# The last chunk's gate: one convolution tap by ScalarE out of PSUM, four by VectorE, none by GpSimd

## The chip, the cores and the metric

One core of a Trainium2 chip runs the whole program. The metric is the device time of one execution in microseconds, given as the median of several runs. Beside the runs stands one profiled execution, from which all rows of the trace come.

## The reference

Attention (4 batches, 8 heads, 576 tokens, head size 64, with rotary positions), then a block of normalisation and two large products with a residual, then a gated block. The change touches the gated block alone, and of it only the part for the last 384 tokens:

```python
def _moe2_ref(x, w_val, conv_w, w_out):
    B, S, D = x.shape
    K = conv_w.shape[0]                                   # 5 taps
    xp = np.concatenate([np.zeros((B, K - 1, D), dtype=np.float32), x], axis=1)
    gate_pre = np.zeros((B, S, D), dtype=np.float32)
    for k in range(K):
        gate_pre += conv_w[k][None, None, :] * xp[:, k:k + S, :]
    gate = 1.0 / (1.0 + np.exp(-gate_pre))
    val = x @ w_val
    return (gate * val @ w_out).astype(np.float32)
```

Each feature's gate is a causal convolution over five tokens: four taps look back by 4 to 1 tokens, and the fifth (k = 4) takes the token itself, unshifted.

## The kernel before

After the attention the tokens are worked off in six chunks of 384 (CH), and the 512 features stand in four blocks of 128 partitions (KT = 4), with a chunk's tokens along the free dimension as two segments of 192. Products are made three times from split operands (hi times hi, lo times hi, hi times lo; lines L863 to L865, `products`). While one chunk's large products run, the gate of the chunk before is worked between them. For the last chunk nothing follows, so its gate stands by itself at the end of the program, in the order that the list `ENDING` writes out; each engine walks that list and does the steps that it has a handler for. No scheduler moves anything: an engine's order is that of the list, and semaphores do the rest.

The steps of the ending, with the engine that does them and the line in the profile, k being the block:

- **tail part**: ScalarE copies the finished rows of `ps_y[k]` (PSUM) to `x_hi` (L1058), VectorE makes the remainder `x_lo` (L1243).
- **tail keep**: ScalarE copies `ps_y[k]` into `x_t` in SBUF (L1063), in the order `KEPT` = 3, 0, 1, 2. GpSimd then copies four columns from one segment in front of the other, the halo (L690).
- **tail value**: TensorE multiplies by `w_val`, 48 matmuls into the four banks of `tail_bank` (`ps_ring` and `ps_h` in the rows).
- **tail conv**: the five taps of a block, accumulated in `gate[:, k]` (`spare` in the rows). VectorE does blocks 0, 1 and 2, one TENSOR_SCALAR for the first tap (L1255) and four SCALAR_TENSOR_TENSOR (L1258) that each wait for the one before. GpSimd does block 3 (`BY_POOL`) with nine TENSOR_TENSOR (L704, L707, L709), through a scratch in `x_tok`.
- **tail sigmoid**: ScalarE (L1070). **tail gated**: VectorE multiplies the value bank by the gate (L1264). **tail gated part**: ScalarE casts to `x_hi` (L1076), VectorE makes `x_lo` (L1268).
- **tail project**: TensorE, for each block in the order `ORDER` = 0, 1, 3, 2, adds 12 matmuls into the four banks `ps_y`; the first waits for all copies out of `ps_y`, each for its block's `x_lo`.
- **tail out**: ScalarE and VectorE copy `ps_y` in turn (L1081, L1274), the SP queue stores.

In the list, blocks 0 and 1 are convolved first, then gated and split, and only then VectorE convolves block 2, while the gate of block 3 comes from GpSimd.

Of the kernel before, what the change touches and what calls it, by code (L numbers as in the profile page):

```python
# [9 lines left out]
ALU = mybir.AluOpType  # L10
ACT = mybir.ActivationFunctionType
AX = mybir.AxisListType

P = 128
# [93 lines left out]
CH = 384  # L108
SEGS = 2
SEG = CH // SEGS  # L110
NT = CH // P
KT = DM // P
FT = FF // P
CONV = 5
HALO = CONV - 1
# [77 lines left out]
        FIRST_CHUNK.append(("slab", n + 1))  # L193


ORDER = (0, 1, 3, 2)
KEPT = (3, 0, 1, 2)
BY_POOL = 3
ENDING = [("tail part", k) for k in range(KT)] + [("tail keep", k) for k in KEPT] + [("tail value", k) for k in range(KT)]
ENDING += [("tail conv", BY_POOL), ("tail conv", 0), ("tail sigmoid", 0), ("tail conv", 1), ("tail sigmoid", 1)]  # L200
for k in (0, 1):
    ENDING += [("tail gated", k), ("tail gated part", k)]
ENDING += [("tail conv", 2), ("tail sigmoid", BY_POOL), ("tail sigmoid", 2), ("tail gated", BY_POOL), ("tail gated part", BY_POOL),
         ("tail gated", 2), ("tail gated part", 2)]
# [13 lines left out]
def program(nc, qk, v, cos, sin, ident, g_ln, w_ch1, w_ch2, w_val, conv_w, w_out, out):  # L218
    x_dram = nc.dram_tensor("x_scratch", [PAIRS * S, P], F32).ap()
    with ExitStack() as ctx:  # L220
        def sem(name):
            return ctx.enter_context(nc.semaphore(name))
# [8 lines left out]
        x_tok = sb("x_tok", [P, 2, DM])  # L231
# [3 lines left out]
        gate = spare[:, 0:KT * CH].rearrange("p (k n) -> p k n", k=KT)  # L235
        x_t = spare[:, KT * CH:].rearrange("p (k s n) -> p k s n", k=KT, s=SEGS)
# [3 lines left out]
        conv_sb = sb("conv_w", [P, KT, CONV])  # L240
        stats = sb("stats", [P, 2, 6])
# [57 lines left out]
        ps_y = [ctx.enter_context(nc.psum_tensor(f"ps_y{n}", [P, 512], F32)) for n in range(KT)]  # L299
# [90 lines left out]
        tail_pool_conv = sem("tail_pool_conv")  # L390
# [234 lines left out]
        def _(pool):  # L625
# [57 lines left out]
                inverse_deviation(0, t)  # L683
            def halo_last(c, k):

                if k == 3:
                    pool.wait_ge(conv_step, KT * CONV * c)
                    pool.tensor_copy(x_t[:, :, 0, 0:HALO], x_t[:, :, 1, SEG:]).then_inc(halo_ready, 1)
                pool.wait_ge(tail_kept, KEPT.index(k) + 1)
                pool.tensor_copy(x_t[:, k, 1, 0:HALO], x_t[:, k, 0, SEG:]).then_inc(tail_halo, 1)  # L690

            def conv_last(c, k):
                if k != BY_POOL:
                    return
                pool.wait_ge(out_stored, 16 * KT * c)
                pool.wait_ge(tail_halo, KEPT.index(k) + 1)
                pool.wait_ge(x_turned, LAST_TURN)
                out_ = gate[:, k, :].rearrange("p (s n) -> p s n", s=SEGS)
                term = x_tok[:, 0, 0:CH].rearrange("p (s n) -> p s n", s=SEGS)
                for w in range(CONV):  # L700
                    weight = conv_sb[:, k, w:w + 1].unsqueeze(2).broadcast_to([P, SEGS, SEG])
                    x = x_t[:, k, :, w:w + SEG]
                    if w == 0:
                        pool.tensor_tensor(out_, x, weight, ALU.mult).then_inc(tail_pool_conv, 1)  # L704
                    else:
                        pool.wait_ge(tail_pool_conv, 2 * w - 1)
                        pool.tensor_tensor(term, x, weight, ALU.mult).then_inc(tail_pool_conv, 1)  # L707
                        pool.wait_ge(tail_pool_conv, 2 * w)
                        pool.tensor_tensor(out_, out_, term, ALU.add).then_inc(tail_pool_conv, 1)  # L709

            run({"stats": inverse_deviation, "keep": halo, "tail keep": halo_last, "tail conv": conv_last})

        @block.tensor
        def _(pe):
# [215 lines left out]
                    last_one.then_inc(tail_values, 1)  # L930

            def project_last(c, n):
                k = ORDER[n]
                if n == 0:
                    pe.wait_ge(tail_kept, KT)
                pe.wait_ge(tail_gated_lo, n + 1)
                for d in range(KT):
                    last_one = products(ps_y[d][:, 0:CH], [w[:, k, :] for w in wo], d,
                                        x_hi[:, k, :], x_lo[:, k, :], n == 0, n == KT - 1)
                    if n == KT - 1:  # L940
                        last_one.then_inc(tail_projected, 1)
# [5 lines left out]
        def _(act):  # L947
# [112 lines left out]
            def keep_last(c, k):  # L1060
                act.wait_ge(tail_lo, k + 1)
                act.wait_ge(halo_ready, 2 * c + 1)
                act.copy(x_t[:, k, :, HALO:], ps_y[k][:, 0:CH].rearrange("p (s n) -> p s n", s=SEGS)).then_inc(tail_kept, 1)  # L1063

            def sigmoid_last(c, k):
                if k == BY_POOL:
                    act.wait_ge(tail_pool_conv, 2 * CONV - 1)
                else:
                    act.wait_ge(tail_conv, CONV * (k + 1))
                act.activation(gate[:, k, :], gate[:, k, :], ACT.Sigmoid).then_inc(tail_sigmoid, 1)  # L1070

            def part_gated_last(c, k):
                act.wait_ge(tail_gated, ORDER.index(k) + 1)
# [15 lines left out]
        def _(dve):  # L1089
# [153 lines left out]
                dve.tensor_tensor(x_lo[:, k, :], ps_y[k][:, 0:CH], x_hi[:, k, :].bitcast(F32), ALU.subtract).then_inc(tail_lo, 1)  # L1243

            def conv_last(c, k):
                if k == BY_POOL:
                    return
# [4 lines left out]
                for w in range(CONV):  # L1252
                    x = x_t[:, k, :, w:w + SEG]
                    if w == 0:
                        dve.tensor_scalar(out_, x, conv_sb[:, k, 0:1], None, ALU.mult).then_inc(tail_conv, 1)  # L1255
                    else:
                        dve.wait_ge(tail_conv, CONV * k + w)
                        dve.scalar_tensor_tensor(out=out_, in0=x, scalar=conv_sb[:, k, w:w + 1],  # L1258
                                                 in1=out_, op0=ALU.mult, op1=ALU.add).then_inc(tail_conv, 1)

            def gated_last(c, k):
                dve.wait_ge(tail_values, 1)
                dve.wait_ge(tail_sigmoid, ORDER.index(k) + 1)
                dve.tensor_tensor(gate[:, k, :], tail_bank[k][:, 0:CH], gate[:, k, :], ALU.mult).then_inc(tail_gated, 1)  # L1264

            def part_gated_last(c, k):
                dve.wait_ge(tail_gated_hi, ORDER.index(k) + 1)
# [44 lines left out]
```

## Time and profile before

| | before |
|---|---|
| median of 3 runs | 843.65 us (840.42 to 845.74) |
| span of the profiled execution | 839.9 us |
| share of the span: TensorE, weight loads, VectorE, ScalarE, GpSimd | 97%, 87%, 50%, 37%, 27% |
| mean granted TensorE clock | 0.988 |

The span runs from the first to the last instruction. A row of the timeline gives the start and the length in us, then engine, line and operation; several alike instructions in a row are merged into one with their count, and the idle time of the engine before them, with what ended it, stands in brackets. DVE is VectorE, ACT ScalarE, POOL GpSimd, PE TensorE. PEclk is the granted clock as a share of 2.4 GHz (0.50 is 1.2 GHz).

### The profile page before, as it was taken

The page shows a single profiled execution, that of the slowest core. Times are in us where ns is not written, and L with a number is a line of the kernel's source. Part 1 is how long each engine was busy: PE and PEld are TensorE (multiplying, and loading weights), DVE is VectorE, ACT ScalarE, POOL GpSimd, SP SyncE. Part 2 cuts the span into 40 slices and gives each one's busy share as a digit, 9 for nine tenths or more (in the row PEclk, how much of TensorE's full clock was granted, in tenths as well). Part 3 has the DMA queues.
Part 4 walks back from the last instruction along what each step waited for, and adds up shares of the span by engine and source line. Part 5 has one row for each costly group of instructions (what it writes and reads, how often), then busy time and mean ns, then how long its engine had stood idle before and what let it go on. Part 6 is the DMA issues. An engine that isn't in the chain of part 4 may idle for free.

```text
span 839.9 us, 13258 instructions
## 1 busy us (share of the span) xinstructions
PE 811.2 (97%) x5128; PEld 730.0 (87%) x5128; DVE 417.6 (50%) x767; ACT 312.0 (37%) x704; POOL 224.8 (27%) x154
## 2 busy tenths in 40 slices
PE   8999999998999989999999999999999999999995
PEld 4576777776776769999999999999999999999995
DVE  4666777787766764423541453045313622343236
ACT  3666667675665642313111311131123112311222
POOL 4967876968776100000000000000000000000022
PEclk9999999999999999999999999999999999999998
DMA  7689899989797353201001100120012000200001
GB/s 203 142 210 223 222 250 220 228 214 230 187 234 197 93 143 124 76 26 51 1 1 63 51 1 1 47 67 1 1 37 76 1 1 20 69 1 1 20 20 37
DMA packets 68781, 79.61 MB, mean 95 GB/s; under 512 B 12529, under 2 KB 52081, under 8 KB 68721
## 3 DMA queue, kind: packets, MB, share of 16 engines
q1 hardware_dynamic: 68288, 78.19, 35.9%
q8 instruction: 41, 0.67, 0.4%
q10 hardware_dynamic: 432, 0.59, 0.2%
q14 instruction: 20, 0.16, 0.1%
HBM read 43.66 MB, written 9.44 MB: 63 GB/s over the span
## 4 chain that ended last, share of the span: by engine, by line
PE 63%; SPq 11%; POOL 10%; DMA 10%; DVE 4%; issue 2%; ACT 0%; POOLq 0%; ACTq 0%; DVEq 0%
SPq L505 8%; PE ps_y L863 8%; PE ps_y L865 8%; PE ps_y L864 8%; PE ps_h L865 7%; PE ps_h L864 7%; PE ps_h L863 7%; DMA qk<-parts 4%; PE ps_ring L865 3%; PE ps_ring L864 3%; PE ps_ring L863 3%; POOL parts L646 3%; DMA swapped<-in_qk 3%; POOL parts L649 3%; DMA x_tok<-x_scratch 3%; PE ps_out L794 2%
## 5 line engine op out<-in xcount | busy, mean ns | idle before, releaser
L1202 DVE SCALAR_TENSOR_TENSOR h_lo<-ps_h,h_hi 128x384 fp32r<-128x384 f32 x96 | 53.5, 557 | 292.7 <-ACT h_hi L1017 292.7
L1017 ACT ACTIVATE h_hi<-ps_h 128x384 fp32r<-128x384 f32 x96 | 47.2, 492 | 320.7 <-PE ps_h L865 320.7
L966 ACT ACTIVATE probs<-ps_scores,neg_max 128x576 f32<-128x576 f32 (+1 forms) x160 | 118.2, 740 | 74.1 <-DVE neg_max L1117 73.5
L1117 DVE TENSOR_REDUCE neg_max<-ps_scores 128x1 f32<-128x576 f32 (+1 forms) x160 | 117.5, 749 | 51.5 <-PE ps_scores L755 41.7
L863 PE MATMUL ps_y<-h_hi,w_hi 128*128 128x384 f32 x384 | 130.4, 340 | 0.0
L863 PE MATMUL ps_h<-normed_hi,w_hi 128*128 128x384 f32 x384 | 128.9, 336 | 0.0
L865 PE MATMUL ps_y<-h_hi,w_lo 128*128 128x384 f32 x384 | 128.8, 335 | 0.0
L864 PE MATMUL ps_y<-h_lo,w_hi 128*128 128x384 f32 x384 | 128.7, 335 | 0.0
L865 PE MATMUL ps_h<-normed_hi,w_lo 128*128 128x384 f32 x384 | 128.4, 334 | 0.0
L864 PE MATMUL ps_h<-normed_lo,w_hi 128*128 128x384 f32 x384 | 128.3, 334 | 0.0
L659 POOL TENSOR_TENSOR rstd<-moments,eps 128x1 f32<-128x1 f32 x18 | 3.4, 191 | 410.3 <-DVE moments L1166 409.6
L754 PE MATMUL ps_scores<-qk 128*128 128x288 f32 x280 | 86.5, 328 | 8.2 <-DMA qk<-parts 7.7
L775 PE MATMUL ps_turn<-ident,probs 128*128 128x128 f32 (+1 forms) x640 | 89.4, 268 | 1.0 <-DVE pt L1126 1.0
L775 PEld LDWEIGHTS ps_turn<-ident,probs 128*128 128x128 f32 (+1 forms) x640 | 70.0, 142 | 12.6 <-ACT probs L966 6.6
L794 PE MATMUL ps_out<-pt,v_main 128*64 128x288 f32 x512 | 77.3, 424 | 0.8 <-DVE pt L1124 0.8
L755 PE MATMUL ps_scores<-qk 128*128 128x288 f32 x280 | 78.1, 297 | 0.0
L864 PEld LDWEIGHTS ps_y<-h_lo,w_hi 128*128 128x128 f32 x384 | 72.6, 189 | 0.0
L863 PEld LDWEIGHTS ps_y<-h_hi,w_hi 128*128 128x128 f32 x384 | 72.6, 189 | 0.0
L865 PEld LDWEIGHTS ps_y<-h_hi,w_lo 128*128 128x128 f32 x384 | 72.4, 188 | 0.0
L864 PEld LDWEIGHTS ps_h<-normed_lo,w_hi 128*128 128x128 f32 x384 | 72.1, 188 | 0.0
L863 PEld LDWEIGHTS ps_h<-normed_hi,w_hi 128*128 128x128 f32 x384 | 72.1, 188 | 0.0
L865 PEld LDWEIGHTS ps_h<-normed_hi,w_lo 128*128 128x128 f32 x384 | 72.1, 188 | 0.0
(142 smaller groups left out, 1294.8 us busy)
## 6 DMA issues: line engine op xcount, KB each, us to landing
raw<-in_qk SPq DMA_DIRECT2D x15, 576.0 KB, 5.6
swapped<-in_qk SPq DMA_DIRECT2D x60, 144.0 KB, 6.0
x_tok<-x_scratch SPq DMA_DIRECT2D x31, 256.0 KB, 3.0
qk<-parts SPq DMA_DIRECT2D x28, 256.0 KB, 4.4
spare<-in_w_ch SPq DMA_DIRECT2D x13, 512.0 KB, 4.2
qk<-parts SPq DMA_DIRECT2D x14, 432.0 KB, 4.5
qk<-parts SPq DMA_DIRECT2D x42, 144.0 KB, 4.3
out_dram<-spare SPq DMA_DIRECT2D x24, 192.0 KB, 1.9
```

What stands on the lines that cost most here:

```text
L505: sp.dma_start(to, part).then_inc(stacked[par], 16)
L754: pe.matmul(ps_scores[h][0:rows, c, 0:NC], lhs, stacked_qk[par][h][:, 1, cols], start=True, stop=False)
L755: last_one = pe.matmul(ps_scores[h][0:rows, c, 0:NC], lhs, stacked_qk[par][h][:, 2, cols], start=False, stop=True)
L775: last_one = pe.transpose(ps_turn[g][:, n * P:n * P + rows], p[0:rows, key:key + P], id_sb[0:rows, 0:rows])
L794: last_one = pe.matmul(ps_out[h * D:(h + 1) * D, 0:NC], lhs, pt[:, block_, cols], start=(n == 0), stop=(n == FULL))
L863: pe.matmul(out_, w_hi, hi, start=opens, stop=False)
L864: pe.matmul(out_, w_hi, lo, start=False, stop=False)
L865: return pe.matmul(out_, w_lo, hi, start=False, stop=closes)
L966: act.activation(p[0:rows, h, :].rearrange("p (c n) -> p c n", c=2), ps_scores[h][0:rows, :, 0:NC], ACT.Exp, bias=neg_max[0:rows, par, t, ...
L1017: act.activation(h_hi[:, f % 2, :], ps_h[f % 2][:, 0:CH], ACT.Relu).then_inc(h_hi_ready, 1)
L1117: dve.tensor_reduce(neg_max[0:rows, pair % 2, t, h:h + 1], ps_scores[h][0:rows, :, 0:NC], AX.XY, ALU.max, negate=True).then_inc(max_ready, 1)
L1202: dve.scalar_tensor_tensor(out=h_lo[:, f % 2, :], in0=ps_h[f % 2][:, 0:CH], scalar=0.0, in1=h_hi[:, f % 2, :].bitcast(F32), op0=ALU.max, o ...
```

## The change

The unshifted tap of each block is no longer made from `x_t`: behind each copy of `ps_y[k]` into `x_t`, ScalarE reads `ps_y[k]` a second time and writes it, scaled by the fifth weight of each partition, into `gate[:, k]`. VectorE adds the other four taps of all four blocks to it by SCALAR_TENSOR_TENSOR, each in place; the TENSOR_SCALAR of the first tap is gone. GpSimd keeps the halo copies and loses its nine operations. The blocks go in the order 0, 1, 2, 3 everywhere. In the list, blocks 0, 1 and 2 are convolved, then gated and split, and only then VectorE convolves block 3. TensorE's first projection now waits for the four taps, since these are the last readers of `ps_y`.

```diff
-ORDER = (0, 1, 3, 2)
-KEPT = (3, 0, 1, 2)
-BY_POOL = 3
-ENDING = [("tail part", k) for k in range(KT)] + [("tail keep", k) for k in KEPT] + [("tail value", k) for k in range(KT)]
-ENDING += [("tail conv", BY_POOL), ("tail conv", 0), ("tail sigmoid", 0), ("tail conv", 1), ("tail sigmoid", 1)]
-for k in (0, 1):
-    ENDING += [("tail gated", k), ("tail gated part", k)]
-ENDING += [("tail conv", 2), ("tail sigmoid", BY_POOL), ("tail sigmoid", 2), ("tail gated", BY_POOL), ("tail gated part", BY_POOL),
-         ("tail gated", 2), ("tail gated part", 2)]
+ENDING = [("tail part", k) for k in range(KT)] + [("tail keep", k) for k in range(KT)] + [("tail value", k) for k in range(KT)]
+ENDING += [("tail conv", 0), ("tail sigmoid", 0), ("tail conv", 1), ("tail sigmoid", 1), ("tail conv", 2), ("tail sigmoid", 2)]
+ENDING += [("tail gated", 0), ("tail gated part", 0), ("tail gated", 1), ("tail gated part", 1),
+           ("tail gated", 2), ("tail gated part", 2),
+           ("tail conv", 3), ("tail sigmoid", 3), ("tail gated", 3), ("tail gated part", 3)]
 ENDING += [("tail project", n) for n in range(KT)] + [("tail out", d) for d in range(KT)]
...
-                if k == 3:
+                if k == 0:
                     pool.wait_ge(conv_step, KT * CONV * c)
                     pool.tensor_copy(x_t[:, :, 0, 0:HALO], x_t[:, :, 1, SEG:]).then_inc(halo_ready, 1)
-                pool.wait_ge(tail_kept, KEPT.index(k) + 1)
+                pool.wait_ge(tail_kept, k + 1)
                 pool.tensor_copy(x_t[:, k, 1, 0:HALO], x_t[:, k, 0, SEG:]).then_inc(tail_halo, 1)
...
                 if n == 0:
-                    pe.wait_ge(tail_kept, KT)
+                    pe.wait_ge(tail_tap, KT)
...
                 act.copy(x_t[:, k, :, HALO:], ps_y[k][:, 0:CH].rearrange("p (s n) -> p s n", s=SEGS)).then_inc(tail_kept, 1)
 
+                if k == 0:
+                    act.wait_ge(out_stored, 16 * KT * c)
+                act.activation(gate[:, k, :], ps_y[k][:, 0:CH], ACT.Copy, scale=conv_sb[:, k, CONV - 1:CONV]).then_inc(tail_tap, 1)
+
             def sigmoid_last(c, k):
-                if k == BY_POOL:
-                    act.wait_ge(tail_pool_conv, 2 * CONV - 1)
-                else:
-                    act.wait_ge(tail_conv, CONV * (k + 1))
+                act.wait_ge(tail_conv, HALO * (k + 1))
...
             def conv_last(c, k):
-                if k == BY_POOL:
-                    return
-                if k == 0:
-                    dve.wait_ge(out_stored, 16 * KT * c)
-                dve.wait_ge(tail_halo, KEPT.index(k) + 1)
+                dve.wait_ge(tail_tap, k + 1)
+                dve.wait_ge(tail_halo, k + 1)
                 out_ = gate[:, k, :].rearrange("p (s n) -> p s n", s=SEGS)
-                for w in range(CONV):
-                    x = x_t[:, k, :, w:w + SEG]
-                    if w == 0:
-                        dve.tensor_scalar(out_, x, conv_sb[:, k, 0:1], None, ALU.mult).then_inc(tail_conv, 1)
-                    else:
-                        dve.wait_ge(tail_conv, CONV * k + w)
-                        dve.scalar_tensor_tensor(out=out_, in0=x, scalar=conv_sb[:, k, w:w + 1],
-                                                 in1=out_, op0=ALU.mult, op1=ALU.add).then_inc(tail_conv, 1)
+                for w in range(HALO):
+                    if w:
+                        dve.wait_ge(tail_conv, HALO * k + w)
+                    dve.scalar_tensor_tensor(out=out_, in0=x_t[:, k, :, w:w + SEG], scalar=conv_sb[:, k, w:w + 1],
+                                             in1=out_, op0=ALU.mult, op1=ALU.add).then_inc(tail_conv, 1)
```

GpSimd's `conv_last` is gone altogether, and the other places put `k` where `ORDER.index(k)` or `ORDER[n]` stood.

On VectorE, from the first convolution of the last chunk to its last split, the rows before are these (`spare` is the gate, and each x4 are the taps of one block):

```order
L1255 TENSOR_SCALAR spare<-spare,conv_w 128x384 [waits tail_halo,out_stored]
L1258 SCALAR_TENSOR_TENSOR spare<-spare,conv_w 128x384 [waits tail_conv] x4
L1255 TENSOR_SCALAR spare<-spare,conv_w 128x384 [waits tail_halo]
L1258 SCALAR_TENSOR_TENSOR spare<-spare,conv_w 128x384 [waits tail_conv] x4
L1264 TENSOR_TENSOR spare<-ps_ring0,spare 128x384 [waits tail_sigmoid,tail_values]
L1268 TENSOR_TENSOR x_lo<-spare,x_hi 128x384 [waits tail_gated_hi]
L1264 TENSOR_TENSOR spare<-ps_ring1,spare 128x384 [waits tail_sigmoid,tail_values]
L1268 TENSOR_TENSOR x_lo<-spare,x_hi 128x384 [waits tail_gated_hi]
L1255 TENSOR_SCALAR spare<-spare,conv_w 128x384 [waits tail_halo]
L1258 SCALAR_TENSOR_TENSOR spare<-spare,conv_w 128x384 [waits tail_conv] x4
L1264 TENSOR_TENSOR spare<-ps_h1,spare 128x384 [waits tail_sigmoid,tail_values]
L1268 TENSOR_TENSOR x_lo<-spare,x_hi 128x384 [waits tail_gated_hi]
```

Behind them one more pair L1264 and L1268 gates and splits block 2. In the changed kernel the same place on VectorE begins with three blocks and goes on so:

```order
L1230 SCALAR_TENSOR_TENSOR spare<-spare,conv_w 128x384 [waits tail_halo,tail_tap]
L1230 SCALAR_TENSOR_TENSOR spare<-spare,conv_w 128x384 [waits tail_conv] x3
...
L1236 TENSOR_TENSOR spare<-ps_ring0,spare 128x384 [waits tail_sigmoid,tail_values]
L1240 TENSOR_TENSOR x_lo<-spare,x_hi 128x384 [waits tail_gated_hi]
L1236 TENSOR_TENSOR spare<-ps_ring1,spare 128x384 [waits tail_sigmoid,tail_values]
L1240 TENSOR_TENSOR x_lo<-spare,x_hi 128x384 [waits tail_gated_hi]
L1236 TENSOR_TENSOR spare<-ps_h0,spare 128x384 [waits tail_sigmoid,tail_values]
L1240 TENSOR_TENSOR x_lo<-spare,x_hi 128x384 [waits tail_gated_hi]
L1230 SCALAR_TENSOR_TENSOR spare<-spare,conv_w 128x384 [waits tail_halo,tail_tap]
L1230 SCALAR_TENSOR_TENSOR spare<-spare,conv_w 128x384 [waits tail_conv] x3
L1236 TENSOR_TENSOR spare<-ps_h1,spare 128x384 [waits tail_sigmoid,tail_values]
L1240 TENSOR_TENSOR x_lo<-spare,x_hi 128x384 [waits tail_gated_hi]
```

Before the first gating VectorE now has 12 operations in place of 10, and behind the gating of three blocks it has a fourth convolution whose gating waits for it alone.

On ScalarE, behind the last cast of `tail part`, the changed kernel has a copy and a tap for each block:

```order
L1035 CAST x_hi<-ps_y3 128x384 [waits tail_rows]
L1040 COPY spare<-ps_y0 128x2x192 [waits halo_ready,tail_lo]
L1044 ACTIVATE spare<-ps_y0,conv_w 128x384 [waits out_stored]
L1040 COPY spare<-ps_y1 128x2x192 [waits halo_ready,tail_lo]
L1044 ACTIVATE spare<-ps_y1,conv_w 128x384
L1040 COPY spare<-ps_y2 128x2x192 [waits halo_ready,tail_lo]
L1044 ACTIVATE spare<-ps_y2,conv_w 128x384
L1040 COPY spare<-ps_y3 128x2x192 [waits halo_ready,tail_lo]
L1044 ACTIVATE spare<-ps_y3,conv_w 128x384
```

The four taps stand between the copies, the first copy is that of block 0, which waits for the first `x_lo` where the one of block 3 waited for the last, and no load of an activation table stands among them.

## Rows read from the trace of the kernel before

**Rows 1.** The page: span, and busy time by engine.

```profile
span 839.9 us, 13258 instructions
PE 811.2 (97%) x5128; PEld 730.0 (87%) x5128; DVE 417.6 (50%) x767; ACT 312.0 (37%) x704; POOL 224.8 (27%) x154
```

**Rows 2.** Timeline of TensorE at the end: start, length, line, instruction.

```profile
819.79 0.34 PE L865 MATMUL ps_h<-x_hi,wv_lo 128*128 128x384 f32 x1
...
826.13 0.66 PE L863 MATMUL ps_y<-x_hi,wo_hi 128*128 128x384 f32 x1 [6.00 <-DVE x_lo L1268]
...
832.20 0.44 PE L863 MATMUL ps_y<-x_hi,wo_hi 128*128 128x384 f32 x1 [0.21 <-DVE x_lo L1268]
...
834.41 0.33 PE L863 MATMUL ps_y<-x_hi,wo_hi 128*128 128x384 f32 x1
...
836.32 0.34 PE L865 MATMUL ps_y<-x_hi,wo_lo 128*128 128x384 f32 x1
```

**Rows 3.** Timeline of VectorE in the ending.

```profile
810.80 2.12 DVE L1243 TENSOR_TENSOR x_lo<-ps_y,x_hi 128x384 fp32r<-128x384 f32 x4 [2.03 <-ACT x_hi L1058]
814.16 0.42 DVE L1255 TENSOR_SCALAR spare<-spare,conv_w 128x384 f32<-128x384 f32 x1 [1.25 <-POOL spare L690]
...
824.30 0.55 DVE L1264 TENSOR_TENSOR spare<-ps_ring,spare 128x384 f32<-128x384 f32 x1
825.43 0.56 DVE L1268 TENSOR_TENSOR x_lo<-spare,x_hi 128x384 fp32r<-128x384 f32 x1 [0.58 <-ACT x_hi L1076]
...
827.50 0.41 DVE L1255 TENSOR_SCALAR spare<-spare,conv_w 128x384 f32<-128x384 f32 x1
827.95 2.58 DVE L1258 SCALAR_TENSOR_TENSOR spare<-spare,conv_w 128x384 f32<-128x384 f32 x4
830.45 0.55 DVE L1264 TENSOR_TENSOR spare<-ps_h,spare 128x384 f32<-128x384 f32 x1
831.58 0.56 DVE L1268 TENSOR_TENSOR x_lo<-spare,x_hi 128x384 fp32r<-128x384 f32 x1 [0.58 <-ACT x_hi L1076]
```

**Rows 4.** Timeline of GpSimd: halo copies, and its last convolution step.

```profile
814.26 0.57 POOL L690 COPY spare<-spare 128x4 f32<-128x4 f32 x2 [0.20 <-ACT spare L1063]
...
824.04 1.20 POOL L709 TENSOR_TENSOR spare<-spare,x_tok 128x384 f32<-128x384 f32 x1
```

**Rows 5.** Groups by form, 814 to 824.4: VectorE's taps (busy us, mean ns).

```profile
L1258 DVE SCALAR_TENSOR_TENSOR spare<-spare,conv_w 128x384 f32<-128x384 f32 x8 | 8.6, 1076 | 0.3
```

**Rows 6.** Chain of waits: first taps of block 0 (start, us, what).

```profile
814.62 0.63 DVE spare L1258
...
815.28 1.08 DVE spare L1258
```

**Rows 7.** Groups by form, whole span, of VectorE and ScalarE.

```profile
L1223 DVE SCALAR_TENSOR_TENSOR spare<-spare,conv_w 128x384 f32<-128x384 f32 x80 | 49.5, 619 | 2.8
...
L1052 ACT CAST w_hi<-spare 128x1024 fp32r<-128x1024 f32 x8 | 8.3, 1041 | 0.7 <-PE ps_turn L809 0.7
...
L989 ACT ACTIVATE w_hi<-spare,g_ln 128x1024 fp32r<-128x1024 f32 x5 | 5.8, 1152 | 0.0
```

**Rows 8.** Timeline of ScalarE in the ending.

```profile
810.28 2.04 ACT L1058 CAST x_hi<-ps_y 128x384 fp32r<-128x384 f32 x4 [2.11 <-PE ps_y L865]
812.95 1.63 ACT L1063 COPY spare<-ps_y 128x384 f32<-128x384 f32 x4 [0.62 <-DVE x_lo L1243]
...
830.57 0.53 ACT L1070 ACTIVATE spare<-spare 128x384 f32<-128x384 f32 x1 [3.15 <-DVE spare L1258]
```

**Rows 9.** Windows: length, then PE, PEld, DVE, ACT, POOL busy; PEclk; DMA.

```profile
822.00:822.50 0.50, 0.00 (x0) 0.00 (x0) 0.47 (x2) 0.00 (x0) 0.50 (x1) 0.93 0.00 0
...
829.00:829.50 0.50, 0.50 (x4) 0.50 (x3) 0.47 (x2) 0.00 (x0) 0.00 (x0) 0.74 0.00 0
```

**Rows 10.** Waits of TensorE from 80 to 90: total, times, longest.

```profile
PE ps_scores L754 <- DMA qk<-parts: 1.4, 1, 1.4
```

**Rows 11.** Window behind that wait, columns as in rows 9.

```profile
85.00:86.00 1.00, 1.00 (x7) 0.59 (x8) 1.00 (x3) 0.69 (x2) 1.00 (x1) 0.58 0.96 214
```

More of the change, by code:

```diff
@@ L389, in program @@
         tail_conv = sem("tail_conv")
-        tail_pool_conv = sem("tail_pool_conv")
+        tail_tap = sem("tail_tap")
         tail_sigmoid = sem("tail_sigmoid")
@@ L684, in halo_last @@
             def halo_last(c, k):
-                if k == 3:
+                if k == 0:
                     pool.wait_ge(conv_step, KT * CONV * c)
                     pool.tensor_copy(x_t[:, :, 0, 0:HALO], x_t[:, :, 1, SEG:]).then_inc(halo_ready, 1)
-                pool.wait_ge(tail_kept, KEPT.index(k) + 1)
+                pool.wait_ge(tail_kept, k + 1)
                 pool.tensor_copy(x_t[:, k, 1, 0:HALO], x_t[:, k, 0, SEG:]).then_inc(tail_halo, 1)
-            def conv_last(c, k):
-                if k != BY_POOL:
-                    return
[L695 to L699, printed above, removed]
-                for w in range(CONV):
-                    weight = conv_sb[:, k, w:w + 1].unsqueeze(2).broadcast_to([P, SEGS, SEG])
-                    x = x_t[:, k, :, w:w + SEG]
-                    if w == 0:
-                        pool.tensor_tensor(out_, x, weight, ALU.mult).then_inc(tail_pool_conv, 1)
-                    else:
[L706 to L711, printed above, removed]
+            run({"stats": inverse_deviation, "keep": halo, "tail keep": halo_last})
         @block.tensor
@@ L932, in project_last @@
             def project_last(c, n):
-                k = ORDER[n]
+                k = n
                 if n == 0:
-                    pe.wait_ge(tail_kept, KT)
+                    pe.wait_ge(tail_tap, KT)
                 pe.wait_ge(tail_gated_lo, n + 1)
@@ L1063, in keep_last @@
                 act.copy(x_t[:, k, :, HALO:], ps_y[k][:, 0:CH].rearrange("p (s n) -> p s n", s=SEGS)).then_inc(tail_kept, 1)
+                if k == 0:
+                    act.wait_ge(out_stored, 16 * KT * c)
+                act.activation(gate[:, k, :], ps_y[k][:, 0:CH], ACT.Copy, scale=conv_sb[:, k, CONV - 1:CONV]).then_inc(tail_tap, 1)
             def sigmoid_last(c, k):
[L1066 to L1069 removed]
+                act.wait_ge(tail_conv, HALO * (k + 1))
                 act.activation(gate[:, k, :], gate[:, k, :], ACT.Sigmoid).then_inc(tail_sigmoid, 1)
             def part_gated_last(c, k):
[L1073 removed]
+                act.wait_ge(tail_gated, k + 1)
                 if k == 0:
@@ L1245, in conv_last @@
             def conv_last(c, k):
-                if k == BY_POOL:
-                    return
-                if k == 0:
-                    dve.wait_ge(out_stored, 16 * KT * c)
-                dve.wait_ge(tail_halo, KEPT.index(k) + 1)
-                out_ = gate[:, k, :].rearrange("p (s n) -> p s n", s=SEGS)
-                for w in range(CONV):
-                    x = x_t[:, k, :, w:w + SEG]
-                    if w == 0:
-                        dve.tensor_scalar(out_, x, conv_sb[:, k, 0:1], None, ALU.mult).then_inc(tail_conv, 1)
-                    else:
-                        dve.wait_ge(tail_conv, CONV * k + w)
-                        dve.scalar_tensor_tensor(out=out_, in0=x, scalar=conv_sb[:, k, w:w + 1],
-                                                 in1=out_, op0=ALU.mult, op1=ALU.add).then_inc(tail_conv, 1)
+                dve.wait_ge(tail_tap, k + 1)
+                dve.wait_ge(tail_halo, k + 1)
+                out_ = gate[:, k, :].rearrange("p (s n) -> p s n", s=SEGS)
+                for w in range(HALO):
[3 more added lines that the diff above has]
+                                             in1=out_, op0=ALU.mult, op1=ALU.add).then_inc(tail_conv, 1)
             def gated_last(c, k):
                 dve.wait_ge(tail_values, 1)
-                dve.wait_ge(tail_sigmoid, ORDER.index(k) + 1)
+                dve.wait_ge(tail_sigmoid, k + 1)
                 dve.tensor_tensor(gate[:, k, :], tail_bank[k][:, 0:CH], gate[:, k, :], ALU.mult).then_inc(tail_gated, 1)
             def part_gated_last(c, k):
-                dve.wait_ge(tail_gated_hi, ORDER.index(k) + 1)
+                dve.wait_ge(tail_gated_hi, k + 1)
                 dve.tensor_tensor(x_lo[:, k, :], gate[:, k, :], x_hi[:, k, :].bitcast(F32),
```

## The prediction

> **What bounds the kernel now.** I read the page first: TensorE is busy for 97% of the span [rows 1], so over most of the program only fewer matmuls would help, and the change removes none. What it can win lies where TensorE waits. The timeline of TensorE shows that place: its last value product ends at 820.13 (819.79 and 0.34), and the first projection starts at 826.13, after 6.00 us of idle time that VectorE's `x_lo` ended; the third group of projections waits 0.21 us more, at 832.20, again for `x_lo` [rows 2]. From there 24 matmuls run without a gap to 836.66 (836.32 and 0.34), and the copies and stores behind them are not touched. So the end is set by when VectorE hands over splits, and the path runs through it: convolution of blocks 0 and 1 from 814.16 until the first gating at 824.30, two blocks of gating until 827.50, convolution of block 2 until 830.53, gating and split, done at 832.14 [rows 3].
>
> Where is VectorE slow on that path? Ten operations take 10.14 us from 814.16 to 824.30. Eight of them are SCALAR_TENSOR_TENSOR with a mean of 1076 ns [rows 5]. The same instruction of the same shape takes 619 ns in the 80 cases of the earlier chunks [rows 7], and the last block, with GpSimd silent since 825.24 [rows 4], takes 2.58 us for four [rows 3]. Within the slow stretch the first one takes 0.63 us and the second 1.08 [rows 6]: what came between is GpSimd's own convolution. I read this as VectorE losing 0.457 us (1076 less 619) on each tap while GpSimd computes.
>
> **The change, step by step.** All times are against the profiled execution, whose span of 839.9 lies 3.75 below the median of 843.65; I take the difference of the ends off the median.
>
> *Start of the convolutions.* ScalarE's casts end at 812.32 (810.28 and 2.04), and a copy out of PSUM takes 0.41 of its queue (four in 1.63) [rows 8]. The first copy may now start behind the casts, since it waits for the first `x_lo` and not for the last, which ends at 812.92 [rows 3]. The tap, scaled out of PSUM by a weight per partition, is not in the trace. It can't be cheaper than the copy, 0.41, and I bound it above by the scaled operation on 1024 columns, 1.15; the same size without a scale takes 1.04 [rows 7], so the scale adds 0.11 and I take 0.52, near the copy, because the shape is the copy's. The first tap is done at 812.32 + 0.41 + 0.52 = 813.25. ScalarE's sigmoid follows VectorE by 0.04 us (830.53 to 830.57 [rows 3, 8]); with the same the other way VectorE starts at 813.29, and the 0.87 saved against 814.16 lies on the path. It could not start before 812.92 (0.37 earlier), and with the dear tap it starts 0.63 later. The other taps are hidden: the fourth is done by 812.32 + 4 x 0.93 = 816.04, and block 3 is wanted at 825.6, the projection later than 822. The wait for the stores, now ScalarE's, was VectorE's before, where a halo copy ended last [rows 3]. The halo copies stay; two take 0.57 [rows 4], and the tap beside them still took 0.63 [rows 6], so I price them at nothing. If they held VectorE up throughout, three would cost about 0.6.
>
> *Three blocks in front of the first gating.* Four taps and the next operation are 2.50 us apart when GpSimd is silent (827.95 to 830.45 [rows 3]). Three blocks: 7.50. The first gating starts at 820.79, where it was 824.30: 3.51 earlier, 0.87 from the start and 2.64 from twelve fast operations in place of ten slow ones. The value products end at 820.13 [rows 2], so they do not hold it, by 0.66.
>
> *The tap on ScalarE rather than VectorE.* A fifth operation per block on VectorE costs 0.45 (827.50 to 827.95 [rows 3]); ScalarE has idle time there. The Trainium skill, "ScalarE: Activation LUTs", section "Rules for kernel authors", says to multiply on VectorE and not on ScalarE. By that rule the four taps would stand on VectorE, 1.8 us on the path, and the gain would be about 2.0 in place of the sum below. The trace agrees that the operation is shorter there (0.41 against the 0.52 I take), but VectorE sets the end and ScalarE does not.
>
> *Gating of three blocks.* Two blocks took 3.20 (824.30 to 827.50), so one takes 1.60 and three 4.80: block 3's convolution starts at 825.59. The first `x_lo` starts 1.13 behind its gating and takes 0.56 [rows 3]: done at 822.48, and TensorE starts 0.14 behind, at 822.62 (825.99 to 826.13 [rows 2, 3]).
>
> *Block 3, now alone and exposed.* Before, GpSimd had made this gate aside, and it was gated while the sigmoid of block 2 ran. Now four taps (2.58, to 828.17), sigmoid (0.04 and 0.53, to 828.74 [rows 8]), gating from 828.78, split 1.13 later and 0.56 long: done at 830.47 [rows 3]. This is what eats into the win of the other place: 832.14 less 830.47 is 1.67. But only 12 matmuls are left behind it, not 24.
>
> *TensorE.* Its last group starts 0.06 behind, at 830.53 (832.14 to 832.20). A group takes 2.25 from 834.41 to 836.66; the one behind a wait took 2.21 to the next one's start where 12 at the usual 0.174 take 2.08, so a wait costs 0.13 more [rows 2]. End: 830.53 + 0.13 + 2.25 = 832.91, against 836.66: **3.75 us earlier**. Are the three groups before done by then? 36 matmuls take 6.25, with the 0.13 from 822.62 to 829.00. In the kernel before, the granted clock fell from 2.4 to 1.2 GHz about 822.4, 2.3 us into the idle time, and came back about 829.25 [rows 9], so TensorE worked at the low level for 3.12 us after its restart and lost half of that, 1.56. With the same loss it is done at 830.56, just when the last split comes. So the clock costs 0.03 at most there; its cover is the wait for block 3.
>
> **Sum.** 843.65 - 3.75 = 839.9 us. With the bounds of the tap and of the halo copies the gain is 3.1 to 4.1, 839.5 to 840.5.
>
> **The rivals.**
>
> *The low clock meets the last group.* If the clock does not fall in the first wait, TensorE is done at 829.00 and waits 1.5 us before the last group. A wait of 1.4 us by the 85th microsecond [rows 10] was followed by a fall to 0.58 of the full clock, well after work had begun again [rows 11]. All twelve matmuls at 1.2 GHz would add 12 x 0.174 = 2.1: 842.0. Against it: the first wait of 2.5 us is about as long as the idle time that brought the fall before, and after that fall no wait is left. The Trainium skill, "TensorE: Matmul & The Clock Gate", section "HAM oscillation", says that waits between groups of products make each group start cold; by that, this is the result. The trace agrees for one wait each in [rows 9, 11]. Chance 0.12.
>
> *VectorE is slow for another reason than GpSimd, as long as TensorE streams.* Then taps take 1.08 until 820.13, about six of them, and 2.9 of the gain goes: 842.8. Against it stand the 80 taps of 619 ns, which ran beside streaming matmuls [rows 7]. Chance 0.06.
>
> *Slower than before.* The taps stay at 1.08 to the end because of what they read, not of what runs beside. Sixteen times 0.457 is 7.3: 3.6 slower, 847.2. It decides from 0.23 a tap (3.75 by 16), that is from a mean of 0.85. For it: every slow tap read this `x_t` in the ending. Against it: so did the four that took 2.58 [rows 3]. Chance 0.04.
>
> That nothing changes in the order is excluded by the rows of the changed program: GpSimd's nine operations are gone, and the taps stand where the text says.
>
> **How the numbers follow.** The forecast has 0.78, the rivals 0.12, 0.06 and 0.04. Its time is 839.9. The runs of before lie from 3.2 below to 2.1 above their median; a median of some runs after will scatter by part of that, which is more than the bounds of the sum. I take some 2.5 below 839.5 and as much above 840.5; that takes in the first two rivals and leaves the slower one out: 837.0 to 843.0. A measurement of this kernel tells about 1%, 8.4 us, from no change; no case reaches that on either side. So "within 1%" holds nearly everything, 0.94, and 0.03 stays on each side for what no case names.
>
> **What would show it.** In the profile after: taps with a mean near 0.62 us; the first tap of ScalarE 0.5 to 0.65 long, the first convolution near 813.3; first gating near 820.8, TensorE idle about 2.5 us there, its first projection near 822.6; the last split near 830.5, 12 matmuls behind it, end 3.7 earlier. The forecast falls if the taps stay above 0.85, if a table load stands before the taps, if the value products end later than 820.8, or if the last twelve matmuls run at half the clock.

## The result, and the profile after

| | before | after |
|---|---|---|
| median (22 runs each, same chip) | 844.18 us (839.96 to 849.65) | **839.83 us** (835.79 to 844.29) |
| ratio, with its 95% interval | | **0.9949** [0.9932, 0.9966] |
| span of the profiled execution | 839.9 | 835.7 |
| busy time of GpSimd | 224.8 [rows 1] | 215.7 |

The kernel became 4.35 us faster by the medians, 2.9 to 5.7 by the interval; 839.9 and a gain of 3.75 were forecast. The page, and after it the timelines of ScalarE, VectorE and TensorE in the ending (start, length, line, instruction; in brackets the idle time and what ended it):

```profile
span 835.7 us, 13256 instructions
...
PE 808.4 (97%) x5128; PEld 727.5 (87%) x5128; DVE 416.3 (50%) x768; ACT 314.0 (38%) x708; POOL 215.7 (26%) x145
```

```profile
810.12 2.04 ACT L1035 CAST x_hi<-ps_y 128x384 fp32r<-128x384 f32 x4 [2.11 <-PE ps_y L842]
...
812.42 0.60 ACT L1044 ACTIVATE spare<-ps_y,conv_w 128x384 f32<-128x384 f32 x1
...
827.96 0.53 ACT L1048 ACTIVATE spare<-spare 128x384 f32<-128x384 f32 x1 [3.12 <-DVE spare L1230]
```

```profile
813.06 7.57 DVE L1230 SCALAR_TENSOR_TENSOR spare<-spare,conv_w 128x384 f32<-128x384 f32 x12 [0.30 <-ACT spare L1044]
...
820.54 0.55 DVE L1236 TENSOR_TENSOR spare<-ps_ring,spare 128x384 f32<-128x384 f32 x1
...
825.35 2.58 DVE L1230 SCALAR_TENSOR_TENSOR spare<-spare,conv_w 128x384 f32<-128x384 f32 x4
...
829.73 0.56 DVE L1240 TENSOR_TENSOR x_lo<-spare,x_hi 128x384 fp32r<-128x384 f32 x1 [0.58 <-ACT x_hi L1054]
```

```profile
822.37 0.53 PE L840 MATMUL ps_y<-x_hi,wo_hi 128*128 128x384 f32 x1 [2.41 <-DVE x_lo L1240]
...
830.34 0.44 PE L840 MATMUL ps_y<-x_hi,wo_hi 128*128 128x384 f32 x1
...
832.37 0.34 PE L842 MATMUL ps_y<-x_hi,wo_lo 128*128 128x384 f32 x1
```

Twelve taps now follow each other in 7.57 us, where ten slow operations took 10.14 [rows 3]. TensorE waits 2.41 us instead of 6.00 [rows 2] and ends at 832.71 (832.37 and 0.34) instead of 836.66.

In what follows the **ending** of a trace is the time from the first cast of the tail part on ScalarE to the end of the last matmul. Before: 810.28 [rows 8] to 836.66 [rows 2], 26.38 us. After: 810.12 to 832.71, 22.59. The ending is **3.79 us shorter**; 3.75 was forecast for it. Of the 4.2 us between the two spans 0.16 lies in front of the first cast and about 0.25 behind the last matmul. The endings are the finer measure here: in the ten profiles below the first cast starts anywhere from 806.6 to 817.1, by work that no edit touches, and that is larger than most of what is asked; two profiles of the same kernel (after, and once more below) agree in their endings to 0.01. Every other ending is that of one execution. Where an experiment differs from after by about 2 us or less, the intervals of the medians overlap, and the difference rests on the endings.

### The profile page after: what moved, and what is told of

Its sections match the earlier page's. It is cut to its first block, busy times and chain, and to the rows that moved or that the text cites. A ratio compares the mean times of both kernels' runs of the same rounds, so it can differ in the third digit from the quotient of the medians.

```text
span 835.7 us, 13256 instructions
## 1 busy us (share of the span) xinstructions
PE 808.4 (97%) x5128; PEld 727.5 (87%) x5128; DVE 416.3 (50%) x768; ACT 314.0 (38%) x708; POOL 215.7 (26%) x145
## 4 chain that ended last, share of the span: by engine, by line
PE 69%; POOL 9%; DMA 9%; SPq 8%; DVE 3%; issue 2%; ACT 0%; ACTq 0%; DVEq 0%; POOLq 0%
PE ps_y L840 8%; PE ps_y L841 8%; PE ps_y L842 8%; PE ps_h L842 7%; PE ps_h L841 7%; PE ps_h L840 7%; SPq L501 5%; DMA swapped<-in_qk 4%; PE ps_ring L842 3%; PE ps_ring L841 3%; PE ps_ring L840 3%; PE ps_out L771 3%; DMA qk<-parts 3%; DMA x_tok<-x_scratch 2%; POOL parts L645 2%; PE ps_turn L752 2%
```

## The experiments

The theory is the prediction's: GpSimd's own convolution made VectorE's taps slow, its end took that away, and ScalarE's tap keeps a fifth operation off VectorE. The rivals: the taps were slow for another reason, or the order of the blocks and the place of the tap brought the gain.

### Before, with GpSimd silent

```diff
 def conv_last(c, k):            # GpSimd
-    if k != BY_POOL:
-        return
+    return
 def sigmoid_last(c, k):         # ScalarE
     if k == BY_POOL:
-        act.wait_ge(tail_pool_conv, 2 * CONV - 1)
+        act.wait_ge(out_stored, 16 * KT * c)
```

> The kernel before without GpSimd's nine operations: block 3's gate is left out (its sigmoid takes what stands in the gate's place), VectorE and all else as before. Theory (GpSimd's own convolution slows VectorE's taps beside it): VectorE's taps fall from a mean of 1.08 us to 0.62 and the TENSOR_SCALAR to 0.41, ten operations take 5.9 us in place of 10.14, the first gating starts as soon as the value products end (about 820.2 in place of 824.30), and the end comes about 4.1 us earlier: near 840. Rival (the taps are slow because of what they read or because TensorE streams): taps stay at 1.08, time stays near 844.

Measured: 0.9924 [0.9896, 0.9952] of before; the ending is 22.25 us (808.52 to 830.77), 4.13 shorter. The groups by form of VectorE in the ending (busy us, mean ns of one) and the timeline of its first gating:

```profile
L1257 DVE SCALAR_TENSOR_TENSOR spare<-spare,conv_w 128x384 f32<-128x384 f32 x12 | 7.4, 618 | 0.4
L1254 DVE TENSOR_SCALAR spare<-spare,conv_w 128x384 f32<-128x384 f32 x3 | 1.2, 415 | 1.2 <-POOL spare L690 1.2
```

```profile
818.41 0.56 DVE L1263 TENSOR_TENSOR spare<-ps_ring,spare 128x384 f32<-128x384 f32 x1
```

The order, the blocks and VectorE's instructions are those of before; GpSimd's nine operations alone are gone, and with them block 3's gate. In before, the first of the eight taps in the mean of 1076 ns [rows 5] began ahead of GpSimd's convolution and took 0.63 us [rows 6]. The other seven had a mean of 1141, and the TENSOR_SCALAR between them took 0.98 us (groups by form from 815.27 to 823.40, and the timeline, both of before):

```profile
L1258 DVE SCALAR_TENSOR_TENSOR spare<-spare,conv_w 128x384 f32<-128x384 f32 x7 | 8.0, 1141 | 0.2
```

```profile
818.65 0.98 DVE L1255 TENSOR_SCALAR spare<-spare,conv_w 128x384 f32<-128x384 f32 x1
```

With GpSimd silent they take 618 ns and 0.41 us. The first gating comes 9.89 us behind the first cast, where it was 14.02 (824.30 less 810.28). So the slow taps were GpSimd's doing, and this alone is worth all that the change brought. It does not follow that the rest of the change is idle: some engine has to make block 3's gate.

### After, with GpSimd computing beside it

The nine operations are put back on GpSimd, into scratch that nobody reads.

```diff
-ENDING += [("tail conv", 0), ("tail sigmoid", 0), ...
+ENDING += [("spare conv", 3), ("tail conv", 0), ("tail sigmoid", 0), ...
+def spare_conv(c, k):           # GpSimd: before's nine tensor_tensor
+    pool.wait_ge(x_turned, LAST_TURN)
+    pool.wait_ge(tail_halo, KT)
+    ...                         # x_t[:, k] times weights, summed in x_tok
```

> The changed kernel, with GpSimd once more doing the nine operations of a block's convolution behind its halo copies, into a scratch that nobody reads. Theory: from about 815.7 to 826 VectorE's taps take about 1.08 us, the first gating moves from 820.5 to about 824.4, the end comes about 3.9 us later than in the changed kernel: near 843.7. Rival (the gain came from the tap on ScalarE and from the order): taps stay at 0.62, time near 839.8.

Measured: 1.0016 [0.9982, 1.0050]; ending 26.92 us (816.20 to 843.12), 4.33 longer than after's. Groups by form of VectorE's taps that began before GpSimd's nine operations and of the other seven ahead of the first gating, the timeline of VectorE, and that of GpSimd's last operation:

```profile
L1247 DVE SCALAR_TENSOR_TENSOR spare<-spare,conv_w 128x384 f32<-128x384 f32 x5 | 3.0, 618 | 0.4 <-ACT spare L1061 0.3
...
L1247 DVE SCALAR_TENSOR_TENSOR spare<-spare,conv_w 128x384 f32<-128x384 f32 x7 | 8.0, 1155 | 0.2
```

```profile
830.38 0.54 DVE L1253 TENSOR_TENSOR spare<-ps_ring,spare 128x384 f32<-128x384 f32 x1
831.50 1.13 DVE L1257 TENSOR_TENSOR x_lo<-spare,x_hi 128x384 fp32r<-128x384 f32 x1 [0.58 <-ACT x_hi L1071]
```

```profile
831.22 0.99 POOL L703 TENSOR_TENSOR x_tok<-x_tok 128x384 f32<-128x384 f32 x1
```

The cause is shown from the other side: the same taps of the same kernel take 618 ns before GpSimd starts and 1155 beside it. The first gating is 3.76 us later behind the first cast than after's (14.18 against 10.42). The other 0.57, which I had not foreseen, is for the most part the first split: GpSimd ran until 832.21, and the split, which reads two inputs in SBUF, took 1.13 us in place of 0.56. The gating just ahead of it, with one input in PSUM, took its usual 0.54 beside the same GpSimd.

The Trainium skill, "SBUF — State Buffer", section "Who interferes with whom", states this: a VectorE instruction with two SBUF inputs contends with a GpSimd instruction that reads SBUF, one with at most one SBUF input and outside the 2-port modes does not. The rows of the taps, the split and the gating agree in both directions. The TENSOR_SCALAR of before has one SBUF input and yet took 0.98 us beside GpSimd instead of 0.41; whether it ran in one of the 2-port modes no run here shows.

### After, with GpSimd copying beside it

Is it two-input work on GpSimd that hurts, or any? Ten copies stand where the nine operations stood.

```diff
+def spare_conv(c, k):           # GpSimd
+    ...
+    for w in range(10):
+        ...
+        pool.tensor_copy(x_tok[:, w % 2, 0:CH]..., x_t[:, k, :, 0:SEG])
```

> The changed kernel, with GpSimd doing ten copies of 384 columns behind its halo copies, one input each, into a scratch that nobody reads. If any reading and writing by GpSimd slows VectorE's taps, they rise towards 1.08 us for as long as the copies run, and the first gating moves later by 0.46 for each tap beside them. If only GpSimd's operations with two inputs do it, the taps stay at 0.62 and the time near 839.8.

Measured: 0.9966 [0.9939, 0.9993]; ending 24.60 us (813.41 to 838.01), 2.01 longer than after's. The timeline of GpSimd, three taps in the chain of waits (start, us, what), the timelines of VectorE's last split and of TensorE, and two windows (length, then PE, PEld, DVE, ACT, POOL busy; granted clock; DMA):

```profile
819.10 7.27 POOL L694 COPY x_tok<-spare 128x384 f32<-128x384 f32 x10
```

```profile
818.85 0.62 DVE spare L1239
819.50 0.75 DVE spare L1239
...
821.71 0.86 DVE spare L1239
```

```profile
834.27 0.56 DVE L1249 TENSOR_TENSOR x_lo<-spare,x_hi 128x384 fp32r<-128x384 f32 x1 [0.58 <-ACT x_hi L1063]
```

```profile
826.93 0.66 PE L849 MATMUL ps_y<-x_hi,wo_hi 128*128 128x384 f32 x1 [3.67 <-DVE x_lo L1249]
```

```profile
830.00:832.00 2.00, 2.00 (x8) 2.00 (x7) 1.89 (x4) 0.00 (x0) 0.00 (x0) 0.50 0.00 0
832.00:834.00 2.00, 2.00 (x12) 2.00 (x11) 1.04 (x2) 0.80 (x2) 0.00 (x0) 0.90 0.00 0
```

One-input work slows the taps too, but less: 0.75 to 0.86 us instead of 0.62. The first gating is 0.98 later and the first projection 1.27 (13.52 behind the first cast against 12.25), yet the end is 2.01 later. The last 0.7 is the clock. TensorE restarted at 826.93 at the low level and stayed at 1.2 GHz until about 832.4, some 5.5 us, so its three groups were not through when the last split was done (834.83); the last group began about 835.8. What hides the low clock in the kernel after was not enough here.

### After, with the unshifted tap back on VectorE

```diff
 def conv_last(c, k):            # VectorE
-    dve.wait_ge(tail_tap, k + 1)
-    for w in range(HALO): ...
+    for w in range(CONV):
+        if w == 0: dve.tensor_scalar(out_, x, conv_sb[:, k, 0:1], None, ALU.mult)
+        else: dve.scalar_tensor_tensor(...)
```

ScalarE's activation goes, and the first projection waits for the copies out of `ps_y` again.

> The changed kernel with the fifth tap back on VectorE (five operations a block, no second reading of PSUM by ScalarE), GpSimd silent, order as changed. Theory: each block costs VectorE 0.45 us more. It starts about 0.1 us earlier, since it needs the halo only; the first gating comes 1.2 later (about 821.8), block 3 adds 0.45, the end comes about 1.7 later than in the changed kernel: near 841.5, 0.3% below before. Rival (VectorE does not set the end): no difference to the changed kernel, 839.8.

Measured: 0.9978 [0.9944, 1.0012]; ending 24.25 us (811.47 to 835.72), 1.66 longer than after's. Timelines of VectorE (first tap, first gating) and of TensorE (first projection, last group), and two windows:

```profile
814.25 0.42 DVE L1228 TENSOR_SCALAR spare<-spare,conv_w 128x384 f32<-128x384 f32 x1
...
823.10 0.55 DVE L1237 TENSOR_TENSOR spare<-ps_ring,spare 128x384 f32<-128x384 f32 x1
```

```profile
824.93 0.66 PE L840 MATMUL ps_y<-x_hi,wo_hi 128*128 128x384 f32 x1 [3.61 <-DVE x_lo L1241]
...
833.36 0.44 PE L840 MATMUL ps_y<-x_hi,wo_hi 128*128 128x384 f32 x1 [0.54 <-DVE x_lo L1241]
```

```profile
826.00:828.00 2.00, 2.00 (x8) 2.00 (x8) 1.42 (x4) 0.51 (x1) 0.00 (x0) 0.52 0.00 0
828.00:830.00 2.00, 2.00 (x13) 2.00 (x12) 1.90 (x4) 0.00 (x0) 0.00 (x0) 1.00 0.00 0
```

The tap is indeed shorter on VectorE, 0.42 us against 0.60 on ScalarE. It costs 1.21 ahead of the first gating (11.63 against 10.42) and another 0.45 on block 3, because VectorE sets the end and ScalarE has nothing to do there. This is the point on which the Trainium skill, "ScalarE: Activation LUTs", section "Rules for kernel authors", would have decided the other way (multiply on VectorE): the runs decide for ScalarE here.

This trace also bears on the last 0.7 beside the copies: TensorE waited 3.61 us here, nearly the 3.67 of that kernel, but the clock was at its full level again about 3.0 us behind the restart instead of 5.5, and the cover held. So that 0.7 does not belong to every wait of this length.

### The two covers: the clock, and block 3

In the kernel after two things end at almost the same time: TensorE's three groups (delayed by the low clock) and the last split. If so, taking either away alone brings next to nothing and both together bring much. First the clock alone, 13 products that nobody needs in TensorE's wait:

```diff
 if n == 0:
     pe.wait_ge(tail_tap, KT)
+    for _ in range(13):
+        pe.matmul(ps_y[3][:, 0:CH], w1[0][:, 0, 0:P], normed_hi[:, 0, :], start=True, stop=True)
```

> The changed kernel with 13 more products of TensorE between the value products and the first projection, on finished operands and into a bank that the projection overwrites: they fill the wait of 2.4 us, so that TensorE does not idle there. Theory (the low clock is paid inside the wait for block 3): the granted clock stays at 1.00, the first three groups of projections are done near 828.8 in place of 830.3, TensorE then waits 1.5 us for the last split, and the end does not move: 839.8. Rival (TensorE sets the end): end 1.5 us earlier, 838.3.

Then block 3 alone: three of its four taps are put into VectorE's idle time between a gating and its split, and the fourth stands behind the last of these splits.

```diff
+ENDING += [("tail tap", n) for n in range(3 * HALO)] + [("tail sigmoid", k) for k in range(3)]
+for k in range(3):
+    ENDING += [("tail gated", k), ("tail tap", 3 * HALO + k), ("tail gated part", k)]
+ENDING += [("tail tap", 4 * HALO - 1), ("tail sigmoid", 3), ("tail gated", 3), ("tail gated part", 3)]
```

> The changed kernel with block 3's four taps on VectorE put into the three gaps in which it waits for ScalarE between gating and split. Theory: the taps cost nothing there, the last split ends near 828.3 in place of 830.3, but TensorE, at the low clock for 3.4 us, is busy with three groups until 830.3 and the end moves by 0.1 us at most: 839.7. Rival (block 3's chain alone sets the end): 2.0 us earlier, 837.8.

And both edits in one kernel:

> Both: 13 products in the wait, and block 3's taps in VectorE's gaps. Theory: neither cover is left, TensorE runs its four groups at the full clock without a wait from 822.4 to 830.9, the end comes 1.8 us earlier than in the changed kernel: 838.0. If the two were independent, the gains of the two alone would add up to it.

| kernel | ratio to before | ending | against after's 22.59 |
|---|---|---|---|
| products in the wait | 0.9960 [0.9932, 0.9989] | 22.58 (806.61 to 829.19) | -0.01 |
| block 3 in the gaps | 0.9939 [0.9912, 0.9966] | 22.39 (817.09 to 839.48) | -0.20 |
| both | 0.9932 [0.9909, 0.9955] | 20.77 (809.43 to 830.20) | **-1.82** |

The medians can't tell these three apart, since their intervals overlap; the endings can. Products in the wait (timeline of TensorE, and the window around the wait before the last group):

```profile
816.29 2.42 PE L914 MATMUL ps_y<-normed_hi,w_hi 128*128 128x384 f32 x13
...
826.83 0.45 PE L840 MATMUL ps_y<-x_hi,wo_hi 128*128 128x384 f32 x1 [1.52 <-DVE x_lo L1242]
```

```profile
826.00:828.00 2.00, 1.17 (x7) 1.18 (x8) 0.56 (x1) 0.52 (x2) 0.00 (x0) 1.00 0.00 0
```

The clock stays at 1.00, the three groups are through early, and TensorE waits 1.52 us for block 3: the same end. Block 3 in the gaps (VectorE's last split, TensorE's last group, and a window of TensorE):

```profile
834.73 0.56 DVE L1241 TENSOR_TENSOR x_lo<-spare,x_hi 128x384 fp32r<-128x384 f32 x1 [0.58 <-ACT x_hi L1054]
```

```profile
837.24 0.33 PE L840 MATMUL ps_y<-x_hi,wo_hi 128*128 128x384 f32 x1
```

```profile
831.00:832.00 1.00, 1.00 (x5) 1.00 (x4) 0.95 (x3) 0.51 (x1) 0.00 (x0) 0.50 0.00 0
```

The last split is done 18.20 us behind the first cast instead of 20.17, but TensorE, for a time at half the clock and without a gap, comes to its last group 1.95 us later. The end moves by 0.20, where 0.1 at most was expected. With both edits no wait is left from the first projection on (timeline of TensorE, first and last product):

```profile
821.60 0.45 PE L840 MATMUL ps_y<-x_hi,wo_hi 128*128 128x384 f32 x1
...
829.86 0.34 PE L842 MATMUL ps_y<-x_hi,wo_lo 128*128 128x384 f32 x1
```

The balance was real, and each half of it hid the other.

### Further along the same way

Two more versions with both edits (10 products instead of 13). In the first, the first gating is moved ahead of block 2's last tap:

```diff
+ENDING += [("tail tap", n) for n in range(3 * HALO - 1)] + [("tail sigmoid", 0), ("tail sigmoid", 1)]
+for k in range(2):
+    ENDING += [("tail gated", k), ("tail tap", 3 * HALO - 1 + k), ("tail gated part", k)] + [("tail sigmoid", 2)] * (k == 0)
+ENDING += [("tail gated", 2), ("tail tap", 3 * HALO + 1), ("tail gated part", 2)]
+ENDING += [("tail tap", 3 * HALO + 2), ("tail tap", 3 * HALO + 3), ("tail sigmoid", 3), ...
```

> As with both, and the first gating goes in front of block 2's last tap, so that it can start when the value products end (near 820.0 in place of 820.5); 10 products fill the shorter wait. Theory: TensorE starts its projections 0.5 us earlier and is the bound from there, end 2.2 us earlier than in the changed kernel: 837.6. Rival (VectorE's last split becomes the bound): as with both, 838.0.

Measured: 0.9935 [0.9912, 0.9958]; ending 20.77 us (809.04 to 829.81), nothing gained over both edits alone. The rival was right. Timeline of TensorE:

```profile
827.43 0.44 PE L841 MATMUL ps_y<-x_hi,wo_hi 128*128 128x384 f32 x1 [0.22 <-DVE x_lo L1244]
```

The first gating did start earlier (9.88 behind the first cast against 10.42), but two taps now stand behind block 2's split, and the last split became what TensorE waits for. So the next version puts all remaining taps of block 3 ahead of that split, and the kernel after ran again beside it:

```diff
-ENDING += [("tail gated", 2), ("tail tap", 3 * HALO + 1), ("tail gated part", 2)]
-ENDING += [("tail tap", 3 * HALO + 2), ("tail tap", 3 * HALO + 3), ("tail sigmoid", 3), ...
+ENDING += [("tail gated", 2)] + [("tail tap", 3 * HALO + w) for w in (1, 2, 3)] + [("tail gated part", 2)]
+ENDING += [("tail sigmoid", 3), ...
```

> As with both and the earlier gating, but block 2's split on VectorE goes behind block 3's last two taps, so that block 3's sigmoid, gating and split come 0.5 us earlier. Theory (with both covers gone the later of TensorE's stream and VectorE's last split sets the end): the wait of 0.22 us before the last group goes, and from the first cast of the ending to the last matmul it takes about 20.2 us, against 22.6 in the changed kernel, 26.4 in the kernel before and 20.8 in the two versions with both. In device time about 2.4 us less than the changed kernel: 837.4. Rival (something else in TensorE's stream sets the end): 20.8 as before, 838.0.

> The changed kernel itself, on the chip and beside the runs of the version above, so that the two can be compared: 0.995 of the kernel before, and 22.6 us from the first cast of the ending to the last matmul.

Measured: 0.9931 [0.9904, 0.9959] for the new version, 0.9977 [0.9951, 1.0003] for the kernel after. The second run of the kernel after missed its 0.995: its interval reaches 1, so these runs alone would not tell it from before. The two intervals just overlap; the endings are 20.45 us (808.87 to 829.32) and 22.60 (811.19 to 833.79), so the new version is 2.15 shorter than after and 5.93 shorter than before. It missed its 20.2 by 0.25. The timelines of VectorE (third split) and TensorE (third group):

```profile
824.28 0.55 DVE L1244 TENSOR_TENSOR x_lo<-spare,x_hi 128x384 fp32r<-128x384 f32 x1
...
824.88 0.45 PE L841 MATMUL ps_y<-x_hi,wo_hi 128*128 128x384 f32 x1
```

The third group starts 0.05 us behind block 2's split (824.83): three taps ahead of that split were a little too many. This is the best version that ran.

## Why the prediction was right, step by step

All times of after are moved by the 0.16 us by which its ending began earlier, so that they stand against the prediction's.

| step | forecast | measured |
|---|---|---|
| ScalarE's tap | 0.52 (0.41 to 1.15) | 0.60 to 0.66 in its row |
| VectorE starts its taps | 813.29 | 813.22 |
| a tap with GpSimd silent | 0.62 | 0.618, mean of 16 |
| first gating | 820.79 | 820.70 |
| first projection | 822.62 | 822.53 |
| TensorE's first wait | about 2.5 | 2.41 |
| last split done | 830.47 | 830.45 |
| last group | 830.53 | 830.50 |
| last matmul ends | 832.91 | 832.87 |

The mean of the taps and the length of ScalarE's are those of the groups by form of after (busy us, mean ns of one):

```profile
L1230 DVE SCALAR_TENSOR_TENSOR spare<-spare,conv_w 128x384 f32<-128x384 f32 x16 | 9.7, 618 | 0.7 <-ACT spare L1044 0.3
L1044 ACT ACTIVATE spare<-ps_y,conv_w 128x384 f32<-128x384 f32 x4 | 2.5, 629 | 0.0
```

**The cause** (VectorE loses time on each tap while GpSimd computes) is shown from both sides: removed from before, 1141 to 618 ns; added to after, 618 to 1155. The prediction's 0.457 us a tap was too small, 0.52 to 0.54 were lost: its mean of 1076 took in the first tap [rows 6], which was not slowed. The sum does not feel it, since it took the whole stretch of 10.14. The rival that VectorE is slow for another reason and the slower rival, taps that stay at 1.08 us, are out by the same rows.

**The tap's length** was underestimated, its cost was not: copies and taps overlap in ScalarE's queue. The first copy begins at 812.05, the first tap at 812.42 and the next copy at 812.90, so a pair takes 0.85, where I added 0.41 and 0.52 to 0.93. Two small errors of mine cancel there but for 0.07.

```profile
812.05 0.49 ACT L1040 COPY spare<-ps_y 128x384 f32<-128x384 f32 x1
812.42 0.60 ACT L1044 ACTIVATE spare<-ps_y,conv_w 128x384 f32<-128x384 f32 x1
812.90 0.50 ACT L1040 COPY spare<-ps_y 128x384 f32<-128x384 f32 x1
```

**The halo copies** at nothing: right for VectorE. It is GpSimd that pays: of its four small copies the two that began well inside a tap took 0.27 and 0.53 us and ended 0.05 behind that tap (which ended at 813.68 and 815.64), the other two took 0.19 (timeline of GpSimd):

```profile
812.60 0.19 POOL L686 COPY spare<-spare 128x4 f32<-128x4 f32 x1 [42.40 <-ACT spare L1040]
813.46 0.27 POOL L686 COPY spare<-spare 128x4 f32<-128x4 f32 x1 [0.67 <-ACT spare L1040]
...
815.16 0.53 POOL L686 COPY spare<-spare 128x4 f32<-128x4 f32 x1 [0.67 <-ACT spare L1040]
```

**The low clock under the wait for block 3** was the part with least margin, and it came much as forecast. The windows of after (columns as above):

```profile
822.50:823.00 0.50, 0.50 (x2) 0.50 (x3) 0.19 (x1) 0.27 (x1) 0.00 (x0) 0.51 0.00 0
...
825.50:826.00 0.50, 0.50 (x3) 0.50 (x3) 0.46 (x2) 0.00 (x0) 0.00 (x0) 0.57 0.00 0
826.00:826.50 0.50, 0.50 (x5) 0.50 (x4) 0.50 (x1) 0.00 (x0) 0.00 (x0) 1.00 0.00 0
```

TensorE works at 1.2 GHz from about 822.5, just behind its restart at 822.37, to about 825.9, 3.4 us where 3.12 were taken from before, and its three groups are through 0.1 us before the last one starts. The experiments show how near this was: with the fall suppressed the end is the same, with block 3 earlier it moves by 0.2 alone, and with TensorE starting 1.27 later at a longer spell of low clock the cover no longer held. The 3.12 came from one trace, and the wait does not tell how long the low clock stays (last section), so that it fitted here is partly luck.

**The rival with the low clock in the last group** did not come: after's last group runs at the full level, 2.37 us from 830.34 to 832.71. Its condition, no fall in the first wait and then a wait of 1.5 us before the last group, was made in the kernel with products in the wait; the clock stayed at 1.00 through the wait of 1.52. So one wait of that length did not bring the fall here, though one of 1.4 was followed by it [rows 10, 11], and so was the wait of 1.88 us in before with GpSimd silent (restart at 820.25, granted clock 0.50 from 822 to 824). What tells them apart was not settled.

**Medians.** 839.83 against 839.9 is closer than the working deserves: the runs of one kernel scatter by 8.5 us (835.79 to 844.29), and the median of the same kernel's twelve later runs was 841.27. What the prediction can claim is the ending, 3.79 against 3.75.

## What to carry to other kernels

When one instruction of one shape has two durations in a trace, ask what runs beside the slow ones before counting instructions: VectorE's sixteen taps for all four blocks, without GpSimd beside them, took less time (9.7 us) than ten operations for two blocks beside it (10.14 [rows 3]), so the help cost more than it took over. Give work to the engine that waits, even where each operation takes longer there, as long as it is not the one that sets the end. And where two chains end within a tenth of a microsecond of each other, test them together: alone, each looked worthless (0.0 and 0.2 us), together they were worth 1.8.

## What the runs showed of the hardware that was not expected

- GpSimd's one-input copies (0.73 us each) slow VectorE's two-input taps as well, from 0.62 to 0.75 and 0.86 us. Beside two-input operations of GpSimd they took 1.14 (before) and 1.16 (after, with GpSimd computing) on average.
- VectorE's product of a PSUM and an SBUF input isn't slowed beside GpSimd (0.54 us), while its neighbour with two SBUF inputs doubles, 0.56 to 1.13. A TENSOR_SCALAR with one SBUF input was slowed as well, 0.41 to 0.98.
- The low clock after a wait lasted differently long: 3.1 us past TensorE's restart before, 3.5 after, 5.5 with GpSimd's copies and 3.0 with the tap on VectorE, for idle times of 6.00, 2.41, 3.67 and 3.61 us. The length of the idle time doesn't order them; what does was not found.
